# A join's products spread over two steps of the first pass, with its input copied out of the load buffer

## What was changed

Five things are edited. PE does `turned` of the first join ahead of the looped steps, and in each step runs `g1`, `bt`, `across` of this join, `turned` of the next join and `joint` of this one. ACT copies the last 16x16 parts out of the load buffer (`d1_now`, laid over `w_tm` and `ktm`, which the first pass doesn't use), and `joint` reads the copy. The load of the next parts waits for `turned` and that copy and not for `joint`; the loads begin one step earlier, and a ninth one is added, which feeds a `turned` whose output nothing reads. The eight stores of inverted parts are issued together at step 11 and not one per step from 12 to 19. `s_now` is gone, since ACT's later signal of `turned` covers it.

```diff
@@ -237,8 +237,9 @@
         s_rows, s_iota = m_.sem("s_rows"), m_.sem("s_iota")
         s_v, s_shift, s_exp, s_hot, s_rank, s_owner, s_at, s_index, s_order = (
             m_.sem(n) for n in ("s_v4", "s_shift", "s_exp", "s_hot", "s_rank", "s_owner", "s_at", "s_index", "s_order"))
-        s_eye, s_now, s_patch = m_.sem("s_eye"), m_.sem("s_now"), m_.sem("s_patch")
+        s_eye, s_patch, s_d1 = (m_.sem(n) for n in ("s_eye", "s_patch", "s_d1"))
         s_ready = m_.sem("s_ready")
+        d1_now = [t[:, :, :].rearrange("q s e -> q (s e)")[:, 0:HS * HB].rearrange("q (s t) -> q s t", t=HB) for t in (w_tm, ktm)]
         block = ctx.enter_context(nc.Block())
         LASTS = {11: 4, 16: 12, 21: 20}
 
@@ -294,24 +295,26 @@
 
             def load_halves(k):
                 if k >= 2:
-                    sp.wait_ge(did["joint"], k - 1)
-                load_stored(k)
+                    sp.wait_ge(did["turned"], k - 1)
+                    sp.wait_ge(s_d1, k - 1)
+                load_stored(min(k, JOINED - 1), k % 2)
 
             def load_inverses(k):
                 if k >= 2:
                     sp.wait_ge(s_ready, k - 1)
                 else:
-                    sp.wait_ge(did["joint"], JOINED - 1 + k)
-                load_stored(k)
-
-            def load_stored(k):
+                    sp.wait_ge(did["turned"], JOINED + 1)
+                    sp.wait_ge(s_d1, JOINED)
+                load_stored(k, k % 2)
+
+            def load_stored(k, s):
                 g, n = k // GROUP, k % GROUP
                 sp.wait_ge(s_tt[g % 3][n], 16 * turn(g, 3))
                 blocks = dram["tt"][g][:, 4 * HS * n:4 * HS * (n + 1), :].rearrange("j (x n f p) t -> f n j x (p t)", x=2, n=2, f=2)
                 for f in two:
                     for half in two:
                         first = HALF * f + B * half
-                        sp.dma_start(inv_in[k % 2][first:first + B].rearrange("j (x p) t -> j x (p t)", x=2), blocks[f, half]).then_inc(s_inv_in[k % 2], 16)
+                        sp.dma_start(inv_in[s][first:first + B].rearrange("j (x p) t -> j x (p t)", x=2), blocks[f, half]).then_inc(s_inv_in[s], 16)
 
             def load_rr(k):
                 if k >= 1:
@@ -358,10 +361,11 @@
                              block_of(k).rearrange("q p t -> q (p t)")).then_inc(s_g1st[k % 2], 16)
                 if 1 <= k <= 4 * GROUP:
                     load_blocks(k - 1)
-                if AT_DVE < k <= AT_DVE + BY_DVE * GROUP:
-                    store_inverses(k - AT_DVE - 1)
-                if AT_JOIN - 2 <= k < AT_JOIN - 2 + JOINED:
-                    load_halves(k - AT_JOIN + 2)
+                if k == AT_DVE:
+                    for j in range(JOINED):
+                        store_inverses(j)
+                if AT_JOIN - 3 <= k <= AT_JOIN - 3 + JOINED:
+                    load_halves(k - AT_JOIN + 3)
                 if k == 21:
                     load_rr(0)
                 if k >= STEPS - 2:
@@ -633,7 +637,13 @@
             def block_for(m):
                 if m >= 2:
                     act.wait_ge(did["across"], m - 1)
-                act.copy(block_now[m % 2][:, :, :], block_of(m)).then_inc(s_now, 1)
+                act.copy(block_now[m % 2][:, :, :], block_of(m))
+
+            def last_half(m):
+                act.wait_ge(s_inv_in[m % 2], 64 * turn(m))
+                if m >= 2:
+                    act.wait_ge(did["joint"], m - 1)
+                act.copy(d1_now[m % 2], inv_in[m % 2][:, :, HB:B]).then_inc(s_d1, 1)
 
             for k in range(STEPS):
                 act.wait_ge(did["g1"], k + 1)
@@ -644,14 +654,9 @@
                         part = slice(HALF * x + B * n, HALF * x + B * n + B)
                         act.copy(by_row(block_of(k)[part]), wide(BA)[part, :, :, B * n:B * n + B])
                 act.copy(by_row(off_all[:, k]), wide(BA)[:, :, :, B:C]).then_inc(out_of["g1"], 1)
-                m = k - AT_JOIN
-                if m in range(JOINED):
-                    act.wait_ge(did["turned"], m + 1)
-                    if m >= 1:
-                        act.wait_ge(did["across"], m)
-                    act.copy(by_row(turned_now), by_slot(BC, 0, B)).then_inc(out_of["turned"], 1)
                 act.wait_ge(did["bt"], k + 1)
                 act.mul(flat(btm_all[:, k]), narrow(BB), -1.0).then_inc(out_of["bt"], 1)
+                m = k - AT_JOIN
                 if m in range(JOINED):
                     act.wait_ge(did["across"], m + 1)
                     if m >= 1:
@@ -659,12 +664,17 @@
                     act.copy(by_row(across_now[:, :, :]), by_slot(BD, 0, HB)).then_inc(out_of["across"], 1)
                 if m + 1 in range(JOINED):
                     block_for(m + 1)
+                    last_half(m + 1)
+                    act.wait_ge(did["turned"], m + 2)
+                    if m >= 0:
+                        act.wait_ge(did["across"], m + 1)
+                    act.copy(by_row(turned_now), by_slot(BC, 0, B)).then_inc(out_of["turned"], 1)
                 if m in range(JOINED):
                     act.wait_ge(did["joint"], m + 1)
                     act.mul(by_row(joint[:, m]), by_slot(BD, 2 * HP * HB, HB), -1.0).then_inc(out_of["joint"], 1)
 
             def prepare(k):
-                act.wait_ge(s_inv_in[k % 2], 64 * (turn(k) + JOINED // 2))
+                act.wait_ge(s_inv_in[k % 2], 64 * (turn(k) + (JOINED + 2 - k % 2) // 2))
                 if k < JOINED:
                     for b in range(4):
                         part = slice(B * b, B * b + HB)
@@ -835,7 +845,7 @@
                 return product
 
             def joint_half(s):
-                return lambda b, p: (across_now[quarter(b), p, :], inv_in[s][quarter(b), p, HB:B])
+                return lambda b, p: (across_now[quarter(b), p, :], d1_now[s][quarter(b), p, :])
 
             def g1_product(count):
                 arrive(s_alpha1, count)
@@ -851,17 +861,17 @@
             with pe.Fori(1, AT_JOIN + 1) as i:
                 g1_product(i)
                 bt_product(i)
+            pe.wait_ge(s_inv_in[0], 64)
+            blocks(turned_half(0), in_two(BC, B), B, B, "turned")
             with pe.Fori(1, JOINED // 2 + 1) as i:
                 for s in two:
                     g1_product(2 * i + (s + AT_JOIN - 1))
-                    arrive(s_inv_in[s], 64 * i)
-                    arrive(out_of["turned"], 2 * i + (s - 1))
-                    blocks(turned_half(s), in_two(BC, B), B, B, "turned")
                     bt_product(2 * i + (s + AT_JOIN - 1))
-                    arrive(s_now, 2 * i + (s - 1))
                     arrive(out_of["turned"], 2 * i + s)
                     arrive(out_of["joint"], 2 * i + (s - 1))
                     blocks(across(s), in_two(BD, HB), B, HB, "across")
+                    arrive(s_inv_in[1 - s], 64 * i + 64 * s)
+                    blocks(turned_half(1 - s), in_two(BC, B), B, B, "turned")
                     arrive(out_of["across"], 2 * i + s)
                     blocks(joint_half(s), in_one(BD, HB), HB, HB, "joint")
             for k in range(AT_JOIN + JOINED, STEPS):
```

## The program it belongs to

```
state[b,h] is 40x40 and starts at zero; for t in 0..767:
    y[t]  = r[t] @ state
    Sa    = state @ a[t]
    state = state * w[t] - outer(Sa, b[t]) + outer(v[t], k[t])
x = y as (3072, 320)
x = experts(x)    # 8 experts, the best one of each token: relu(x @ w1[e]) @ w2[e] * gate
out = dense(x)    # h = x @ w_in; g = max(h,0) + alpha*min(h,0); out = g @ w_out
```

## Where the time went without the edit

| what | before |
|---|---|
| median of three runs | 1095.89 us |
| the profiled execution, its span | 1102.51 us, 1100.7 us |
| busy: PE, DVE, ACT, POOL | 982.2, 601.6, 318.5, 279.7 us |
| DVE busy, 94 to 140 us | 34.42 of 46 us |
| PE busy, 94 to 140 us | 34.36 of 46 us |
| POOL busy, 94 to 140 us | 42.54 of 46 us |
| PE's granted clock, 94 to 140 us | 1.00 |
| share of the DMA engines in use, 68 to 72 us | 0.00 |
| share of the DMA engines in use, 72 to 82 us, in pieces of 2 us | 0.77, 0.35, 0.72, 0.71, 0.98 |

### One profiled run, no edit

The page is one execution under the profiler, slowest core; times in us unless marked ns, Lnnn a source line. Parts: engine busy times, 40 slices in busy tenths (PEclk is TensorE's granted clock), DMA queues, the critical chain, the costliest instruction groups (busy, mean ns, idle before and its releaser), DMA issues. The chain is left out here.

```text
span 1100.7 us, 47298 instructions
## 1 busy us (share of the span) xinstructions
PE 982.2 (89%) x21105; PEld 860.9 (78%) x21106; DVE 601.6 (55%) x968; ACT 318.5 (29%) x731; POOL 279.7 (25%) x349
## 2 busy tenths in 40 slices
PE   3425779999999889999999999979999999999997
PEld 3425659888888867888878888858999998999996
DVE  8996857789978662111211111136656565656654
ACT  5534545655555420000000000021121222222211
POOL 1019987888700003114620100041101000000000
PEclk9999988899999998999999999989999999999999
DMA  6856756788878527998775554321010101010101
GB/s 231 227 164 167 240 160 204 215 245 252 256 243 245 154 91 223 325 295 276 231 248 179 177 169 157 114 78 31 24 25 25 24 1 25 1 24 1 25 1 24
DMA packets 119663, 159.46 MB, mean 145 GB/s; under 512 B 60100, under 2 KB 90708, under 8 KB 119220
## 3 DMA queue, kind: packets, MB, share of 16 engines
q1 hardware_dynamic: 109316, 128.33, 37.9%
q0 software_dynamic: 5824, 25.28, 7.8%
q10 hardware_dynamic: 4464, 5.08, 1.3%
HBM read 133.02 MB, written 19.23 MB: 138 GB/s over the span
## 5 line engine op out<-in xcount | busy, mean ns | idle before, releaser
L1058 DVE TENSOR_SCALAR ht<-h_bank 128x512 f32<-128x512 f32 x62 | 42.9, 692 | 240.9 <-PE h_bank L1035 240.9
L1295 ACT CAST g_hi<-g 128x512 fp32r<-128x512 f32 x96 | 59.6, 620 | 280.3 <-DVE g L1253 280.3
L1046 PE MATMUL y_bank<-w_all,ht 128*128 x496 | 138.6, 432 | 0.0
L1035 PE MATMUL h_bank<-xt,w 128*128 128x128 f32 x992 | 122.0, 283 | 0.0
L1183 PE MATMUL y_bank<-w_out_hi,g_hi 128*128 128x320 f32 x384 | 119.4, 311 | 1.7 <-DVE g_lo L1233 1.7
L1035 PEld LDWEIGHTS h_bank<-xt,w 128*128 128x128 f32 x992 | 116.1, 196 | 3.9 <-issue 0.2
L1183 PE MATMUL y_bank<-w_out_hi,g_lo 128*128 128x320 f32 x384 | 118.7, 309 | 0.0
L1046 PEld LDWEIGHTS y_bank<-w_all,ht 128*128 128x128 f32 x496 | 91.8, 190 | 34.3
L1183 PE MATMUL y_bank<-w_out_lo,g_hi 128*128 128x320 f32 x384 | 118.5, 309 | 0.0
L1170 PE MATMUL h_bank<-xt_hi,w_in_hi 128*128 128x512 f32 x288 | 115.1, 400 | 1.3 <-DVE xt_hi L1216 1.3
L1170 PE MATMUL h_bank<-xt_hi,w_in_lo 128*128 128x512 f32 x288 | 113.6, 394 | 0.0
(11 more groups left out here) (183 smaller groups left out, 1709.2 us busy)
## 6 DMA issues: line engine op xcount, KB each, us to landing
w<-w_in SPq DMA_DIRECT2D x31, 1024.0 KB, 6.7
t_in<-wab_in SPq DMA_DIRECT2D x24, 776.0 KB, 6.3
t_in<-wak_in SPq DMA_DIRECT2D x24, 776.0 KB, 5.8
w_all<-w_in POOLq DMA_DIRECT2D x8, 1280.0 KB, 9.1
rr<-rr_in SPq DMA_DIRECT2D x24, 384.0 KB, 3.3
w_rest<-w_in SPq DMA_DIRECT2D x62, 128.0 KB, 3.8
vt<-vt_in SPq DMA_DIRECT2D x24, 256.0 KB, 3.3
vtm<-vtm_in SPq DMA_DIRECT2D x24, 240.0 KB
```

The lines of the kernel that those rows point to most:

```text
L1035: last = pe.matmul(h_bank[s][h][:, f * ET:(f + 1) * ET], w1[s][:, k, (FH * h + f) * PARTS:(FH * h + f + 1) * PARTS], xt[s][:, k, :], start ...
L1046: last = pe.matmul(y_bank[s][:, 0:FEAT], ht[s][:, f, :], w2[:, ds(e * W2 + f * FEAT, FEAT)], start=f == 0, stop=f == NF - 1)
L1058: dve.tensor_scalar(ht[s][:, FH * n:FH * n + FH, :].rearrange("q f t -> q (f t)"), h_bank[s][n][:, :], 0.0, None, ALU.max).then_inc(s_relu, 1)
L1295: act.copy(g_hi[j % RING][:, :], g[j % 2][:, :]).then_inc(s_ghi, 1)
```

## Expected

A DVE-PE loop through `second` and `bt` bounds the first pass; 3.5 us from late steps and about 5 us from the first three intervals, less 0.9 us extra `turned` and a 1 to 2 us late load, give about 7 us: 1089 us (1083 to 1096).

## Timing with the edit

The edit saved 0.6% of the run time.

The changed kernel took 1091.5 us, the median of 20 runs (1086.17 to 1096.71), beside 1097.99 us for the kernel before, 20 runs as well (1090.73 to 1107.7). The ratio is 0.994, 95% interval 0.9921 to 0.996: 6.5 us less by the medians. The profiled execution took 1087.87 us, with a span of 1086.1 us.

What follows compares the result with a forecast made beforehand.

Steps and rivals of the forecast that it cites:

- the bound and the late steps: First pass, steps 18 to 23: DVE-PE loop; step falls from 5.9 to about 5.2 us, 3.5 us over five steps.
- the first three intervals: First pass, intervals of 10.4, 8.5 and 5.7 us: load wait and part of idle time go, about 5 us.
- a late load: First pass: the load of step 15 queues behind the eight stores and may come 1 to 2 us late.
- PE's time without a visible cause: First run of PE's loop body: 4.3 us standing on nothing the profile shows, most expected to stay.
- the stores at once: Eight stores in a stretch of idle DMA engines; a cost, as step 15's load may come 1 to 2 us late.
- The way to the other side: Small packets of eight stores delay next loads some 10 us, DVE starves at steps 15 and 16; 1099 us.
- a first pass about 7 us shorter: First pass ends about 7 us earlier and what follows moves with it; the second pass doesn't change.

Runs made afterwards that it cites:

- the 6.21 us step: Late step of the kernel before with only `bt` moved ahead of `turned`, straight behind `g1`: 1099.72 us, ratio 0.9998.

## Review

### Why the prediction was right, and which of its terms were wrong

**The main cause.** In steps 15 to 22 of the first pass, PE had three dependent products of a join, `turned`, `across` and `joint`, with a copy by ACT between each two, and `bt`, the product that DVE's next `second` waits for, behind `turned`. With `turned` of the next join laid between `across` and `joint` of this one, PE no longer waits for the copy of `turned`, `bt` comes sooner, and DVE becomes the bound: a step went from 5.93 to 5.17 us, and to 5.19 us in a second execution. This gives 3.7 to 3.8 us of the 6.5 us, and it is the part that came in both executions. It needs its supply: of the changed kernel's parts, moving `bt` alone left the time at a ratio of 0.9998, the stores together alone at 1.0002, and the new order and copy with spread stores and later loads at 1.0012. With the stores together in both and the loads of parts beginning at step 13 in both, the new order and the copy took the late step from 5.92 to 5.04 us and the ratio from 1.0002 to 0.9932.

**Right: the bound and the late steps.** I said that DVE and PE hold each other up through `second` and `bt`, that PE's own work would fit in about 5.0 us, and that DVE's own work of about 5.1 us would then set a step of 5.2 us and give 3.5 us over five steps. Measured: 5.17 us and 3.8 us (29.63 - 25.86), with DVE without idle time and PE waiting 0.5 to 0.9 us for it in each of these steps. PE needed less than I said: from the start of `g1` to the end of `joint` a late step took it 4.4 us (111.24 to 115.65 us). Since DVE was the bound, this changed nothing in the sum.

**Mis-sized: the first three intervals.** I took about 5 us from the three steps from 15 to 18 (10.4, 8.5 and 5.7 us before) and 1 to 2 us off for a late load. They came to 8.1, 9.2 and 4.6 us, so 2.8 us less, and in the second execution of the same kernel to 23.6 us in all, 1.1 us less than the 24.6 us of before. Two things ate the gain. The first is PE's time without a visible cause, of which I expected most of 4.3 us to stay. I had read only the line of the join's products; with that of `g1` and `bt` it was 7.3 us before. Between `g1` of step 15 and `g1` of step 17, the first two steps of the joined loop, it was 5.7 us before, 6.4 us in the first execution of the changed kernel and 8.9 us in the second. The second is the late load, which was not one: DVE waited four times, 5.4 us from 76 us on, 0.78 us for the load right behind the stores and 4.6 us in the three after it. The stores are not the cause of most of this, since with the stores together and the loads of parts a step later DVE waited 1.7 us. It is the earlier loads of parts, which stand ahead of the 776 KB loads in SyncE's queue: the load of step 16 was issued at 79.3 us, behind a set of four that took 3.6 us to issue, and at 76.5 us in the kernel before. In all, step 15 began 0.8 and 1.2 us later after step 14 than before.

**Left out: what the copy and the early stores are for.** I counted the stores at once only as a cost and gave the copy no part in the sum. The sum rests on SyncE's queue being clear. With the stores back at one per step and the loads of parts a step later, PE waited 18.6 us for parts, and the way from step 14 to 23 took 60.5 us, more than the 58.4 us of before; with the stores together and the loads still late it took 56.3 us, and the timed gain was there (ratio 0.9932). Without the copy SyncE stood in its wait for `joint`, and the 776 KB loads behind it came late: DVE waited 15.4 us for loads, and the second pass began 3.6 us later than before, counted from step 14 (72.4 against 68.8 us). Putting the 776 KB load first, still without the copy, brought DVE's wait for the loads of that kind down from 11.4 to 3.0 us and PE's wait for parts up from 9.3 to 13.4 us, 5.3 us of it ahead of the first `turned`, whose load the edit itself made late; the ratio went from 0.9992 to 0.9946, with intervals that overlap.

**The way to the other side** was that small packets of the stores starve DVE by some 10 us. Its direction was seen and its size was not: the stores kept SyncE 6.3 us and DVE lost 0.78 us on the first load behind them. On the DMA side, the Trainium skill says in "DMA: Bandwidth & Descriptors", section "Queues, rings and completion order", that each DMA engine takes up the descriptors of one queue in ring order. No run here shows that order by itself: the 776 KB load behind the stores, which DVE waited for until 80 us, landed 6.6 us after its issue, beside a median of 6.2 us for the two issued from 67 to 77 us in the kernel before, and what made it late is that it was issued at 73.4 us and not at 71.5.

**What stays open.** I summed up a first pass about 7 us shorter, and so 1089 us, from a kernel before of 1095.89 us in three runs; over 20 runs it took 1097.99 us, and the changed one 1091.5. The start of the second pass came 6.5 us sooner after step 14 in one execution and 4.0 us in the other (68.8 less 62.3 and 64.8), and the medians fell by 6.5 us. That the medians come so close to 7 us is partly luck, since some of their gain arose behind the first pass. The granted clock stood near 0.50 for about 20 us after 150 us in the profile before, for about 7 us in that of the changed kernel and about 14 us in its repeat. Over 45 timed runs of the kernel before, in two groups beside the experiments, a straight line gives 0.62 us less for each 0.001 more of mean granted clock (correlation -0.86). The changed kernel's 20 runs have a mean clock of 0.9808, and those 45 runs 0.9782, which would be 1.6 us, an estimate; with the line and the mean of either group alone (0.9796 and 0.9763) it is 0.8 or 2.6 us. The clock of the 20 runs of the kernel before that belong to the 6.5 us is not on record. The higher clock may well belong to the change: the kernel with later loads, the one without the copy and with the load first, and the repeat have a mean clock of 0.9817 over 24 runs, and the kernel before beside them 0.9763 over 19. That would also explain a part of why the first two of these gained more time (ratios 0.9932 and 0.9946) than their first passes show (1.4 us, and 0.6 us lost). What in the change moves the clock, no run here shows.

### What to carry to other kernels

When several dependent small products with copies between them share an engine with a stream of its own, put the next item's independent product into the gap; moving the stream's own product forward is not enough, as the 6.21 us step shows. Before that, ask what each product's operand comes from: taking a product up a step earlier moves its load's deadline by a step too, and here the new order was worth nothing while a store stood ahead of each load (ratio 1.0012), and 0.9932 once the stores were out of the way. And on a queue that issues in order, look at what stands behind a wait: here a small load's wait for its buffer held back the large load that fed another engine.

### What the runs showed of the hardware that was not expected

- In the late steps, from 105 to 133 us, a set of four 32 KB loads took 3.3 to 4.1 us to issue on SyncE while a 128 KB store stood ahead of it in the same step, and 1.7 to 1.9 us without one. In the kernel with spread stores both are seen within 6 us of each other. The store isn't all of it: in the early steps the sets of the changed kernel took 2.7 to 5.3 us with no store ahead, but with a 128 KB load of blocks:

```profile
81.14 0.31 SPq L287 DMA_DIRECT2D blk<-g_mid  x1
81.50 5.31 SPq L317 DMA_DIRECT2D inv_in<-tt_mid  x4
```

  From 108 to 132 us the DMA engines moved 5,749 packets in the kernel before, with three of the stores among them, and 2,643 in the changed one, with none.
- DVE's own step isn't constant. The same instructions early in the joined steps, while POOL's operands were small, and later, in the changed kernel:

```profile
83.42 0.68 DVE L449 TENSOR_TENSOR alpha<-t_in,wq 128x512 f32<-128x512 f32 x1
...
87.92 0.20 DVE L439 RECIPROCAL restart<-suf 128x8 f32<-128x8 f32 x1
...
115.15 1.12 DVE L449 TENSOR_TENSOR alpha<-t_in,wq 128x512 f32<-128x512 f32 x1
116.19 1.73 DVE L434 TENSOR_TENSOR_SCAN suf<-t_in,restart 128x528 f32<-128x528 f32 x1
117.96 0.20 DVE L439 RECIPROCAL restart<-suf 128x8 f32<-128x8 f32 x1
118.19 1.28 DVE L441 TENSOR_TENSOR_SCAN wq<-t_in,restart 128x528 f32<-128x528 f32 x1
```

  The multiply grew from 0.68 to 1.12 us and the first scan from 1.26 to 1.73 us; the reciprocal stayed at 0.20 us. The Trainium skill has a rule for this in "SBUF — State Buffer", section "Who interferes with whom": a DVE instruction with two inputs in SBUF gets in the way of a GpSimd instruction that reads SBUF, and one with a single input doesn't. The trace agrees for these three; the second scan, with two inputs as well, stayed at 1.28 us. No run here takes POOL's work away, so this isn't shown as the cause. It matters, as this slower DVE is what sets the step of the changed kernel.
- Steps 14 to 18 took 26.82 us in one execution of the changed kernel and 28.83 us in another, with PE's unexplained waits ahead of the join's products at 5.7 and 8.2 us. The mean of the late steps agreed within 0.02 us. A gain in the stretch where a loop body runs for the first time needs more than one trace.
